# Attention's softmax and the MLP's high parts move between VectorE and ScalarE in the first MLP

**Trace summary.** How to read it: one execution, slowest core, us unless ns; L and a number is a source line. 1 busy time by engine, 2 the same in 40 slices (tenths; PEclk the granted TensorE clock), 3 DMA queues, 4 the chain that set the end, 5 groups by cost and what they waited for, 6 DMA issues and landing times.

```text
span 1179.5 us, 16542 instructions
## 1 busy us (share of the span) xinstructions
PE 1156.0 (98%) x6432; PEld 941.8 (80%) x6432; DVE 659.6 (56%) x875; ACT 410.3 (35%) x669; POOL 369.2 (31%) x346
## 2 busy tenths in 40 slices
PE   7999999999999999999999999999999999999998
PEld 6788788878878887888887788887888887888887
DVE  4654545555554555542246666667576567566665
ACT  5654433443343444335344222223212223222111
POOL 3653344215434421540034431114241114111110
PEclk9999999999999999999999999999999999999999
DMA  8533344345434433530314544444744445544442
GB/s 257 146 115 94 121 157 143 116 140 181 153 112 146 154 117 139 174 131 36 125 72 158 191 157 156 154 156 172 264 154 154 154 155 185 203 161 161 161 161 107
DMA packets 44139, 176.63 MB, mean 150 GB/s; under 512 B 5024, under 2 KB 5408, under 8 KB 36384
## 3 DMA queue, kind: packets, MB, share of 16 engines
q1 hardware_dynamic: 35136, 84.10, 21.1%
q0 software_dynamic: 7776, 84.94, 19.7%
q10 hardware_dynamic: 1152, 6.55, 1.4%
HBM read 134.68 MB, written 40.89 MB: 149 GB/s over the span
## 4 chain that ended last, share of the span: by engine, by line
PE 88%; DVE 7%; DMA 2%; ACT 1%; issue 1%; POOL 1%; ACTq 0%; DVEq 0%
PE ps L641 9%; PE ps L644 9%; PE ps L643 9%; PE ps L595 8%; PE ps L596 7%; PE ps L597 7%; PE ps L570 7%; PE ps L572 7%; PE ps L571 7%; PE ps L662 5%; PE ps L660 5%; PE ps L661 5%; PE ps L563 2%; PE ps L551 2%; PE ps L538 1%; DMA wv_parts<-w_in_scratch 1%
## 5 line engine op out<-in xcount | busy, mean ns | idle before, releaser
L1043 DVE TENSOR_TENSOR c_half<-ps,c_half 128x512 f32<-128x512 f32 x180 | 124.1, 690 | 78.4 <-PE ps L644 75.5
L988 DVE TENSOR_SCALAR hid<-hid,sb_col 128x512 f32<-128x512 f32 x96 | 67.8, 706 | 162.8 <-ACT hid L795 162.8
L595 PE MATMUL ps<-hid_hi,w_hi 128*128 128x512 f32 x384 | 154.2, 402 | 3.1 <-DVE hid_lo L996 3.1
L570 PE MATMUL ps<-x_hi,w_hi 128*128 128x512 f32 x384 | 153.5, 400 | 0.0
L571 PE MATMUL ps<-x_lo,w_hi 128*128 128x512 f32 x384 | 150.6, 392 | 0.0
L572 PE MATMUL ps<-x_hi,w_lo 128*128 128x512 f32 x384 | 150.5, 392 | 0.0
L596 PE MATMUL ps<-hid_lo,w_hi 128*128 128x512 f32 x384 | 150.1, 391 | 0.0
L597 PE MATMUL ps<-hid_hi,w_lo 128*128 128x512 f32 x384 | 149.8, 390 | 0.0
L469 POOL TENSOR_TENSOR sg<-c_half,sg 128x512 f32<-128x512 f32 x54 | 69.7, 1292 | 222.8 <-ACT sg L853 221.8
L793 ACT ACTIVATE hid<-ps 128x512 f32<-128x512 f32 x96 | 57.3, 597 | 187.5 <-PE ps L572 187.5
L1073 DVE TENSOR_TENSOR acc<-ps,acc 128x512 f32<-128x512 f32 x120 | 81.6, 688 | 62.2 <-PE ps L662 62.1
(11 more groups left out here) (99 smaller groups left out, 1946.7 us busy)
## 6 DMA issues: line engine op xcount, KB each, us to landing
wg_parts<-w_in_scratch POOLq DMA_DIRECT2D x18, 1792.0 KB, 8.9
wv_parts<-w_in_scratch POOLq DMA_DIRECT2D x18, 1792.0 KB, 7.6
w_in_scratch<-y_sb SPq DMA_DIRECT2D x48, 448.0 KB, 2.6
wo<-w_out_scratch POOLq DMA_DIRECT2D x18, 1024.0 KB, 5.2
stage<-w SPq DMA_DIRECT2D x68, 256.0 KB, 3.6
k_sb<-k_t SPq DMA_DIRECT2D x20, 384.0 KB, 3.8
v_sb<-v_t SPq DMA_DIRECT2D x20, 384.0 KB, 3.4
x_scratch<-y_sb ACTq DMA_DIRECT2D x6, 1024.0 KB, 3.9
```

What stands on the lines that cost most here:

```text
L570: nc.tensor.matmul(bank, hi, x_hi[:, k, :], start=(k == 0), stop=False)
L595: nc.tensor.matmul(y_ps[d], hi, hid_hi[:, f % 4, :], start=(f == 0), stop=False)
```

**Starting point.**

| what | before |
|---|---|
| time, median of 3 runs | 1181.62 us (1180.78 to 1182.47) |
| the profiled execution: time, span | 1181.36 us, 1179.5 us |
| TensorE busy over the span | 1156.0 us (98%) |
| VectorE, ScalarE, GpSimd busy | 659.6, 410.3, 369.2 us |
| granted TensorE clock, 140 to 150 us | 0.83 |
| granted TensorE clock, 150 to 180 us | 1.00 |

**Task.**

```python
scores = scale * np.matmul(q_c, k_full.transpose(0, 1, 3, 2))
scores = scores - np.max(scores, axis=-1, keepdims=True)
a = np.exp(scores)
a = a / (np.sum(a, axis=-1, keepdims=True) + 1e-09)
out[:, :, c_start:c_end] = np.matmul(a, v_full)
...
h = x @ w_in                   # first MLP: 3072 tokens, 512 -> 2048 -> 512
r = np.maximum(h, 0.0)
g = s * (r * r) + b
return (g @ w_out).astype(np.float32)
...
g = x @ w_gate                 # second MLP: 512 -> 1536 -> 512
silu = g * (1.0 / (1.0 + np.exp(-g)))
val = x @ w_val
return (silu * val @ w_out).astype(np.float32)
```

**Change tried.** The diff is on the kernel's ScalarE and VectorE programs for blocks with attention. VectorE keeps mask, maximum and sum; instead of subtracting the maximum from the scores it multiplies the eight maxima of a row by minus the scale, and ScalarE's exp takes them as bias, in eight instructions of 96 columns. ScalarE also normalises, in eight instructions with the inverse sum as scale, one step after the scores, behind that step's high part. The high part `hid_hi` is made on ScalarE from the square with the factor s and the summand b, and no longer from VectorE's g; VectorE writes g to a tile of its own, `g_sb`, for the low part. The high and low parts have three buffers, not four.

```diff
--- before.py
+++ after.py
@@ -113,9 +113,11 @@
             x_hi = sb("x_hi", [P, DK, TB], F32R, one)
             x_lo = sb("x_lo", [P, DK, TB], F32R, one)
 
+
             hid = sb("hid", [P, 2, TB], F32, one)
-            hid_hi = sb("hid_hi", [P, 4, TB], F32R, one)
-            hid_lo = sb("hid_lo", [P, 4, TB], F32R, one)
+            g_sb = sb("g_sb", [P, TB], F32, one)
+            hid_hi = sb("hid_hi", [P, 3, TB], F32R, one)
+            hid_lo = sb("hid_lo", [P, 3, TB], F32R, one)
             y_sb = sb("y_sb", [P, DK * TB], F32, one)
 
 
@@ -592,9 +594,9 @@
                     if f == 0:
                         pe.wait_ge(y_free, DK * t + d + 1)
                     hi, lo = (piece(w, 2 * f + 1)[:, d * P:(d + 1) * P] for w in ("hi", "lo"))
-                    nc.tensor.matmul(y_ps[d], hi, hid_hi[:, f % 4, :], start=(f == 0), stop=False)
-                    nc.tensor.matmul(y_ps[d], hi, hid_lo[:, f % 4, :], start=False, stop=False)
-                    last = nc.tensor.matmul(y_ps[d], lo, hid_hi[:, f % 4, :], start=False, stop=(f == NF1 - 1))
+                    nc.tensor.matmul(y_ps[d], hi, hid_hi[:, f % 3, :], start=(f == 0), stop=False)
+                    nc.tensor.matmul(y_ps[d], hi, hid_lo[:, f % 3, :], start=False, stop=False)
+                    last = nc.tensor.matmul(y_ps[d], lo, hid_hi[:, f % 3, :], start=False, stop=(f == NF1 - 1))
                     if f == NF1 - 1 and d < DK - 1:
                         last.then_inc(y_ready, 1)
                 last.then_inc(g_used, 1)
@@ -725,9 +727,19 @@
                 nc.scalar.copy(piece("hi", n), stage[:, n % STAGES, :]).then_inc(w_hi_ready, 1)
 
             def exp(n):
+
                 act.wait_ge(shifted, n - NPAIR + 1)
-                scores = s_of(n // NPAIR, n % NPAIR)
-                nc.scalar.activation(scores, scores, ACT.Exp, scale=SCALE).then_inc(exp_ready, 1)
+                for i in range(2 * NPACK):
+                    scores = s_of(n // NPAIR, n % NPAIR)[:, i * GK:(i + 1) * GK]
+                    last = nc.scalar.activation(scores, scores, ACT.Exp, bias=row_max[:, n % 2, i:i + 1], scale=SCALE)
+                last.then_inc(exp_ready, 1)
+
+            def normalise(n):
+                act.wait_ge(sum_ready, 3 * n + 3)
+                for i in range(2 * NPACK):
+                    probs = s_of(n // NPAIR, n % NPAIR)[:, i * GK:(i + 1) * GK]
+                    last = nc.scalar.activation(probs, probs, ACT.Copy, scale=row_inv[:, n % 2, i:i + 1])
+                last.then_inc(probs_ready, 1)
 
             def first_exp(pair):
 
@@ -795,12 +807,15 @@
                     nc.scalar.activation(hid[:, f % 2, :], hid[:, f % 2, :], ACT.Square).then_inc(square_ready, 1)
                     for n in splits[f]:
                         split_weight(n)
-                    act.wait_ge(g_ready, NF1 * t + f + 1)
-                    if f >= 4:
-                        act.wait_ge(g_used, NF1 * t + f - 3)
-                    nc.scalar.copy(hid_hi[:, f % 4, :], hid[:, f % 2, :]).then_inc(g_hi_ready, 1)
+                    act.wait_ge(square_ready, NF1 * t + f + 1)
+                    if f >= 3:
+                        act.wait_ge(g_used, NF1 * t + f - 2)
+                    nc.scalar.activation(hid_hi[:, f % 3, :], hid[:, f % 2, :], ACT.Identity, bias=sb_col[:, 1:2],
+                                         scale=sb_col[:, 0:1]).then_inc(g_hi_ready, 1)
                     if with_attention and f in S_STEP:
                         exp(first + S_STEP.index(f))
+                    if with_attention and f - 1 in S_STEP:
+                        normalise(first + S_STEP.index(f - 1))
                     if with_attention and f in O_STEP:
                         take_o(first + O_STEP.index(f))
                     if not with_attention:
@@ -846,6 +861,7 @@
             first_split(NPAIR - 1)
             for n in range(NPAIR, EARLY):
                 split_weight(n)
+            act.wait_ge(sb_in, 16)
             for t in range(NB):
                 mlp1_block(t, t < NB - 1, SPLIT_FIRST if t == 0 else SPLIT_NONE)
 
@@ -918,11 +934,10 @@
                 dve.wait_ge(scores_taken, n - NPAIR + 1)
                 nc.vector.tensor_reduce(row_max[:, n % 2, :], rows(n), AX_X, ALU.max).then_inc(max_ready, 1)
 
-            def subtract_max(n):
+            def shift_max(n):
                 dve.wait_ge(max_ready, n - NPAIR + 1)
-                nc.vector.tensor_tensor(rows(n), rows(n),
-                                        row_max[:, n % 2, :].unsqueeze(2).to_broadcast([P, 2 * NPACK, GK]),
-                                        ALU.subtract).then_inc(shifted, 1)
+                nc.vector.tensor_scalar(row_max[:, n % 2, :], row_max[:, n % 2, :], -SCALE, None,
+                                        ALU.mult).then_inc(shifted, 1)
 
             def find_sum(n):
                 dve.wait_ge(exp_ready, n + 1)
@@ -938,12 +953,6 @@
                 if n >= 2:
                     wait_probs(dve, n - 2)
                 nc.vector.reciprocal(row_inv[:, n % 2, :], row_sum[:, n % 2, :]).then_inc(sum_ready, 1)
-
-            def normalise(n):
-                dve.wait_ge(sum_ready, 3 * n + 3)
-                nc.vector.tensor_tensor(rows(n), rows(n),
-                                        row_inv[:, n % 2, :].unsqueeze(2).to_broadcast([P, 2 * NPACK, GK]),
-                                        ALU.mult).then_inc(probs_ready, 1)
 
             def split_x(t, k):
                 dve.wait_ge(x_hi_ready, DK * t + k + 1)
@@ -975,26 +984,25 @@
             def mlp1_block(t, with_attention):
                 first = NPAIR * (t + 1)
                 for f in range(NF1):
-                    summed = with_attention and f - 1 in S_STEP
-                    scored = with_attention and f in S_STEP
-                    if summed:
+                    if with_attention and f - 1 in S_STEP:
                         n = first + S_STEP.index(f - 1)
                         find_sum(n)
                         add_eps(n)
                         invert_sum(n)
-                    if scored:
+                    if with_attention and f in S_STEP:
                         take_scores(first + S_STEP.index(f), att_ps)
                     dve.wait_ge(square_ready, NF1 * t + f + 1)
-                    nc.vector.tensor_scalar(hid[:, f % 2, :], hid[:, f % 2, :], sb_col[:, 0:1], sb_col[:, 1:2],
+
+                    dve.wait_ge(g_split, NF1 * t + f)
+                    nc.vector.tensor_scalar(g_sb[:, :], hid[:, f % 2, :], sb_col[:, 0:1], sb_col[:, 1:2],
                                             ALU.mult, ALU.add).then_inc(g_ready, 1)
-                    if summed:
-                        normalise(first + S_STEP.index(f - 1))
-                    if scored:
+                    if with_attention and f in S_STEP:
                         find_max(first + S_STEP.index(f))
-                        subtract_max(first + S_STEP.index(f))
+                        shift_max(first + S_STEP.index(f))
+                    dve.wait_ge(g_ready, NF1 * t + f + 1)
                     dve.wait_ge(g_hi_ready, NF1 * t + f + 1)
-                    nc.vector.tensor_tensor(hid_lo[:, f % 4, :], hid[:, f % 2, :],
-                                            hid_hi[:, f % 4, :].bitcast(F32), ALU.subtract).then_inc(g_split, 1)
+                    nc.vector.tensor_tensor(hid_lo[:, f % 3, :], g_sb[:, :], hid_hi[:, f % 3, :].bitcast(F32),
+                                            ALU.subtract).then_inc(g_split, 1)
                     if not with_attention:
                         prepare_second(f)
                 if with_attention:
```

**Predicted.** TensorE was taken to bound the first MLP, its only waits being 6.7 us before the probabilities' transposes and 1.5 us for low parts. The sum was 1181.6 - 9.4 + 2.5, about 1175 us, range 1171 to 1180.

**After the run.** Change in run time: +0.48%.

| | before | changed |
|---|---|---|
| time, median of 5 runs each | 1181.59 us (1180.47 to 1182.47) | 1187.89 us (1186.48 to 1188.32) |
| ratio to before | | 1.0048, 95% interval 1.0035 to 1.0061 |
| span of the profiled execution | 1179.5 us | 1185.1 us |
| VectorE, ScalarE busy | 659.6, 410.3 us | 618.3, 498.5 us |

The change made the kernel slower by 0.5%, where a gain of 0.6% was forecast. (The ratios in this text are estimates from all runs, with an interval, and can differ a little from the quotient of the two medians, which is 1.0053 here.) VectorE has 41 us less to do and ScalarE 88 us more.

What follows compares the result with a forecast made beforehand.

Steps and rivals of the forecast that it cites:

- where the sum had 0.3 us: Path from mask to probabilities at block starts: the product on eight columns replacing VectorE's subtraction was counted at 0.3 us.
- the forecast gain of 9.4 us: Four block starts, first MLP: about 5 us of waits, 1 us of low parts' waits and 3.4 us of clock returned.
- where the sum had 2.5: First block: ScalarE's two weight splits precede normalisation; transposes wait about 3 us, partly made good; about 2.5 us lost.
- not 8.4 to 8.9: Block starts: path from the mask's start to the end of normalisation becomes 8.4 to 8.9 us, against 11.5 before.
- the terms forecast for the four other starts: Four block starts: about 5 us of waits, 1 us of the low parts' and 3.4 us of clock returned.
- The wait of 0 to 0.6 us forecast for each block start: TensorE before the transposes of attention's probabilities: 0 to 0.6 us of wait left at each of the four block starts.
- not 8.7 to 9.2: Block starts: TensorE arrives at the transposes about 8.7 to 9.2 us after the mask's start.
- The prediction's own strongest way to a slower time: Every block start: ScalarE's serial pieces come later than estimated and the clock falls each time, about 1185 us; slower 0.07.

**Why the prediction was wrong.**

The forecast was 1175 us (1171 to 1180), faster by 0.6%; measured were 1187.89 us against 1181.59, slower by 0.48% (0.35% to 0.61%). It was wrong in two terms of its sum. The main cause is that GpSimd held a small product on VectorE for 2.13 us at four block starts, where the sum had 0.3 us: the forecast gain of 9.4 us didn't come, and with this product alone moved to ScalarE the kernel took 1174.40 us. What then made the kernel slower, and not just equal, was mostly the first block: it took 3.6 us longer, of 5.6 us between the two profiled executions, where the sum had 2.5.

**The gain of 9.4 us at the four other block starts didn't come.** The prediction counted 0.3 us, with no row for it, for the product of the eight maxima that replaces the subtraction. It took 2.13 us at each of the four, because GpSimd's subtraction on 896 columns began 0.02 to 0.03 us ahead of it and VectorE could not go on until that ended. So the path from mask to probabilities was 10.8 to 11.4 us, not 8.4 to 8.9; the waits at these four places were 10.7 us, not 0 to 2.4, against 6.7 before; and the clock fell at two of them, as before. Two runs show that this is the step that failed. With the product alone moved to ScalarE (0.22 us there) the path was 8.9 us, the waits 2.4 us and the time 1174.40 us. With the product left on VectorE and GpSimd's work alone begun later, it took 0.17 us, the waits were 2.3 us and the time 1175.27 us. The Trainium skill says in "SBUF — State Buffer", section "Who interferes with whom", that a VectorE operation of the product's kind can take the port pair that it shares with GpSimd, and that the one which comes second is blocked until the first has ended. The product's 2.13 us beside GpSimd's 2.12 agree.

**The reading behind the gain was wrong, too.** At the second block's start the profile before showed a subtraction of 2.92 us and a normalisation of 2.78 us, and the prediction took them for the cost of having these two operations on VectorE, to be saved by moving them. About 1.9 us of each was waiting for GpSimd; the operations themselves take 0.96 and 0.95 us. What belonged to the place and time fell on the next operation that stood there. The trace of the kernel before had this at the later block starts, in the chain that ended last (start us, us; L944 is the normalisation, L933 a small operation on eight sums per row):

```profile
246.15 0.18 DVE row_sum L933
...
246.97 1.97 DVE s_sb L944
...
349.75 2.77 DVE s_sb L944
...
453.42 1.26 DVE row_sum L933
...
455.32 0.88 DVE s_sb L944
```

The normalisation took 1.97 and 0.88 us at the third and fifth blocks' starts, so the path there was 9.9 us and the wait 1.0 to 1.1, not the 11.4 and 2.3 of the second and fourth. At the fifth the wait fell on an operation on eight columns, which took 1.26 us and not 0.18; GpSimd's subtraction on 512 columns had begun 0.07 us ahead of it and took 1.29. In the kernel before, with only GpSimd's start put later, the path was 6.9 us and the time 1169.58 us, 0.9905 of before (0.9885 to 0.9925), while the changed kernel with the same delay took 1175.27 us; more than half of that difference lies in its first block. Where nothing is held the change makes the path 2.0 us longer (8.9 against 6.9): eight exps take 2.24 us where one took 0.85, and eight instructions of normalisation 2.23 us where one took 0.95.

**The loss in the first block was counted too small.** The prediction gave it 2.5 us: normalisation on ScalarE stands behind relu, square, two weight splits and the high part of the next tile. The mechanism was right. The transposes there waited 3.68 us, where they had not waited before, and the granted clock over 45 to 50 us, behind that wait, was 0.66 (TensorE at 1.2 GHz for part of it, about 1.7 us lost), which the prediction had left out. Against this stand a wait for a low part that became 0.7 us shorter and a wait of 0.85 us for ScalarE's copy of the transposes that went. From the first block's scores to the second's the changed kernel took 3.6 us longer. With subtraction, exp and normalisation of this one block put back as they were, and all else changed, the kernel took 1180.74 us, 0.9999 of the kernel before (0.9990 to 1.0009). That run takes back the whole slowdown, but only 3.4 of the 6.2 us between its profiled execution and that of the changed kernel lie in the block; with the product on ScalarE as well, the same step gave 3.3 us.

**What was right.** Behind 30 us TensorE's added waits in the first MLP lay at block starts, the first block's among them, as forecast. With the product on ScalarE the terms forecast for the four other starts came out nearly as counted: waits 6.7 to 2.4 us (4.3 against 5), waits for low parts 1.5 us less (against 1), both falls of the clock gone (3.4). The wait of 0 to 0.6 us forecast for each block start is then 0.6 us. It is the upper end because the groups of eight instructions took 2.24 and 2.23 us, not 2.0, and because TensorE was ready for the transposes 8.35 us after the mask's start, not 8.7 to 9.2. With the product on ScalarE and the first block as before, the kernel took 1171.13 us. The prediction's own strongest way to a slower time, ScalarE's pieces coming late and the clock falling at every block start, at 1185 us, named the place but not the cause: the pieces came late because the product ahead of them was held, and the clock fell at two of the four. It had slower at 7 chances in 100.

**What stays open.** Of the 5.6 us between the two profiled spans, 1.4 were lost ahead of the first block's scores, in code that the change doesn't touch but for one wait on ScalarE: the granted clock there was 0.81 to 0.85 in each 5 us from 5 to 25 us, and 1.00 before. It was also low, from 15 to 25 us, in the runs with the product on ScalarE and with GpSimd later, and 1.00 in the three runs whose first block was as before, two of which have that wait, too. The mean clock of a whole execution was 0.993 or 0.994 in all five runs of the changed kernel, and anything from 0.994 to 0.999 in the ten runs with the first block alone put back. Chance or a tie to the first block's code was not settled. The high parts from squares and the three buffers were not tried alone, and it is not shown that they shortened the waits for low parts: the 1.5 us at the four block starts also went in the kernel before once GpSimd began later, and the first block's wait for a low part, 1.6 us before and 0.9 in the changed kernel, was 1.7 us with subtraction, exp and normalisation alone put back there.

**What to carry to other kernels.**

An operation that shows 2 to 3 us in one place and 1 us elsewhere may be waiting inside its own duration, and moving it away then hands the wait to whatever stands there next, even eight columns; ask first which engine is busy then, and whether that work can begin later. Here one added wait on GpSimd in the kernel before gave 0.95%, while moving the held operations made it slower. When work is moved to an engine with time to spare, look at each stage's own queue: the first block had the weight splits on the same engine, and this one block of six took 3.6 us longer.

**What the runs showed of the hardware that was not expected.**

A VectorE product on 128x8 elements took 0.17 us alone and 2.12 us beside a GpSimd operation that had begun just before it; the maximum over 768 columns, a reduction, took 0.94 us both beside GpSimd's cast of 896 columns and without it. In the cases here the operation that began second was the one that grew: with the product moved away, VectorE's subtraction for the low part (0.68 us) began at 141.41 us and GpSimd's at 141.50, and then it was GpSimd's that grew, from 2.12 to 2.57 us.

Eight ScalarE instructions on 96 columns from SBUF took 2.24 us, eight from PSUM in the kernel before 1.96 to 2.02.

The length of a wait alone did not say whether TensorE's clock falls: in the changed kernel it fell behind waits of 3.68, 3.12 and 2.56 us and not behind 2.51 and 2.52; in the kernel before it fell behind 2.29 and 2.26. With the first block put back it fell behind one wait of 2.51 us and not behind two others of 2.51.
